# Expert 0's first-layer weights assembled by DMA from the pair's common product, and the gate logits placed ahead of the first products of 384 columns

**Trace summary.** How to read it: one execution, slowest core, us unless ns; L and a number is a source line. 1 busy time by engine, 2 the same in 40 slices (tenths; PEclk the granted TensorE clock), 3 DMA queues, 4 the chain that set the end, 5 groups by cost and what they waited for, 6 DMA issues and landing times.

```text
span 974.8 us, 19467 instructions
## 1 busy us (share of the span) xinstructions
PE 962.1 (99%) x7347; PEld 903.8 (93%) x7347; DVE 521.6 (54%) x1068; ACT 350.8 (36%) x753; POOL 176.2 (18%) x162
## 2 busy tenths in 40 slices
PE   8989999999999999999999999999999999999998
PEld 5778866689999999999999999999999999999997
DVE  6898855246554444444444444444444444444444
ACT  4776641223333333333333333333333333333332
POOL 5787731320043000300030003000300030000000
PEclk9999999999999999999999999999999999999999
DMA  6779899960002000200020002000200010000111
GB/s 190 217 226 253 251 283 400 322 188 1 1 2 76 1 0 0 77 1 0 0 75 0 0 0 75 0 0 8 67 0 0 15 60 0 0 1 22 40 40 61
DMA packets 25551, 71.97 MB, mean 74 GB/s; under 512 B 3680, under 2 KB 10592, under 8 KB 23456
## 3 DMA queue, kind: packets, MB, share of 16 engines
q1 hardware_dynamic: 25216, 71.14, 23.6%
q10 hardware_dynamic: 288, 0.20, 0.1%
HBM read 63.72 MB, written 3.93 MB: 69 GB/s over the span
## 4 chain that ended last, share of the span: by engine, by line
PE 94%; DVE 3%; ACT 1%; issue 1%; ACTq 0%; POOL 0%; DMA 0%; DVEq 0%; POOLq 0%
PE bank L973 23%; PE bank L971 23%; PE bank L972 23%; PE bank L961 9%; PE bank L560 2%; PE bank L614 2%; PE bank L604 2%; PE bank L622 1%; PE bank L1224 1%; PE bank L547 1%; PE bank L1184 1%; PE bank L1203 1%; PE bank L532 1%; PE bank L575 1%; PE bank L1214 1%
## 5 line engine op out<-in xcount | busy, mean ns | idle before, releaser
L985 DVE SCALAR_TENSOR_TENSOR h_lo<-bank,h_hi 128x384 fp32r<-128x384 f32 x512 | 285.5, 558 | 365.7 <-ACT h_hi L980 365.3
L972 PE MATMUL bank<-w_lo,h_hi 128*128 128x320 f32 x1536 | 475.1, 309 | 0.0
L971 PE MATMUL bank<-w_hi,h_hi 128*128 128x320 f32 x1536 | 474.6, 309 | 0.0
L973 PE MATMUL bank<-w_hi,h_lo 128*128 128x320 f32 x1536 | 474.6, 309 | 0.0
L980 ACT ACTIVATE h_hi<-bank 128x384 fp32r<-128x384 f32 x512 | 251.3, 491 | 511.1 <-PE bank L961 511.1
L973 PEld LDWEIGHTS bank<-w_hi,h_lo 128*128 128x128 f32 x1536 | 288.7, 188 | 0.0
L971 PEld LDWEIGHTS bank<-w_hi,h_hi 128*128 128x128 f32 x1536 | 288.7, 188 | 0.0
L972 PEld LDWEIGHTS bank<-w_lo,h_hi 128*128 128x128 f32 x1536 | 288.7, 188 | 0.0
L961 PE MATMUL bank<-cT,a_buf 128*128 (+1 forms) x512 | 174.4, 341 | 0.0
L961 PEld LDWEIGHTS bank<-cT,a_buf 128*128 128x128 f32 x512 | 96.4, 188 | 4.0 <-issue 3.8
L1491 POOL CAST w_hi<-raw 128x2560 fp32r<-128x2560 f32 x6 | 14.0, 2326 | 452.3 <-DMA raw<-in_m_w 452.3
(11 more groups left out here) (181 smaller groups left out, 537.6 us busy)
## 6 DMA issues: line engine op xcount, KB each, us to landing
s_w<-in_s_w SPq DMA_DIRECT2D x8, 1280.0 KB, 14.2
raw<-in_m_w SPq DMA_DIRECT2D x8, 1280.0 KB, 5.8
nat<-in_nat SPq DMA_DIRECT2D x24, 372.0 KB, 6.4
s_w<-in_s_w SPq DMA_DIRECT2D x16, 512.0 KB, 8.3
m_w<-in_m_w SPq DMA_DIRECT2D x8, 1024.0 KB, 16.9
qk<-in_qk_t SPq DMA_DIRECT2D x48, 160.0 KB
x<-in_o_nat SPq DMA_DIRECT2D x6, 640.0 KB, 7.4
out<-acc SPq DMA_DIRECT2D x8, 480.0 KB, 2.8
```

What stands on the lines that cost most here:

```text
L971: pe.matmul(dst, h_hi[j % HBUF][:, cols], w2_hi[par][:, j, :], start=j == 0, stop=False)
L972: pe.matmul(dst, h_hi[j % HBUF][:, cols], w2_lo[par][:, j, :], start=False, stop=False)
L973: last = pe.matmul(dst, h_lo[j % HBUF][:, cols], w2_hi[par][:, j, :], start=False, stop=j == FJ - 1)
L985: dve.scalar_tensor_tensor(h_lo[j % HBUF][:, :], bank[6 + j % 2][:, 0:TB], 0.0, h_hi[j % HBUF][:, :].bitcast(F32), ALU.max, ALU.subtract). ...
```

**Timings so far.**

| what | value |
|---|---|
| median of the runs | 975.59 us |
| the profiled execution's own time | 976.47 us |
| its span in the trace | 974.8 us |
| TensorE busy (matmul) | 962.1 us, 99% of the span |
| VectorE, ScalarE, GpSimd busy | 521.6, 350.8, 176.2 us |
| start of the first `down` product of expert 0 | 190.81 us |
| share of DMA time in use, 180 to 183 us and 187 to 190.3 us | 1.02 and 1.01 |
| granted TensorE clock, 187 to 190.3, 190.3 to 193, 193 to 196 us | 0.89, 0.51, 1.00 |

**Reference program.**

```python
# first mixture: 32 slots
slot_out[e] = np.maximum(slot_input[e] @ w1[e], 0) @ w2[e]
x = c @ slot_out.reshape(32, 320)          # c: softmax of 3072 x 32
# second mixture
logits = x @ w_gate                        # 3072 x 8
P = np.exp(logits - logits.max())          # then 8 rounds of row and column sums
for e in range(8):
    out += P[:, e:e+1] * (np.maximum(x @ w1[e], 0) @ w2[e])
```

**Change tried.**

`first_a`, `round_first` and `low_first` are gone. `pair_a(0)` is moved ahead of the first block, and `a_buf[0]` is filled by eight DMAs out of `a_hi` and `a_lo`: the four with the rounded part are issued by ScalarE, the four with the rest by SyncE. The products that give the gate logits come ahead of the first two `up` products, with one `keep_busy` product between them. In the queue of SyncE the load of `raw[1]` and the wait for the rest part now come ahead of the weights of pairs 1 to 3. The loads of the output gate share two semaphores.

```diff
+    def load_half(eng, par, pair, half, name, rows=range(4)):
+        for row in rows:
+            part = (a_hi, a_hi, a_lo, a_lo)[row]
+            src = NSLOT * (2 * par + half)
+            eng.dma_start(a_buf[par][NSLOT * row:NSLOT * (row + 1), HALF * half:HALF * (half + 1)].bitcast(F32),
+                         part[src:src + NSLOT, bass.ds(pair, 1), :].rearrange("s a f -> s (a f)").bitcast(F32))\
+              .then_inc(sem(name), 16)
...
@@ middle_sp
         main_w1(0, 1, "m_w1_in0")
+        sp.dma_start(raw[1][:, :, :], m_w2[1]).then_inc(sem("raw_in1"), 16)
+        sp.wait_ge(sem("a_ready"), 1)
+        for half in range(2):
+            load_half(sp, 0, 0, half, f"a_first_in{half}", range(2, 4))
         for pair in range(1, NE // 2):
             sp.wait_ge(sem("second_done"), 2 * pair)
...
-        sp.dma_start(raw[1][:, :, :], m_w2[1]).then_inc(sem("raw_in1"), 16)
-        sp.wait_ge(sem("a_ready"), 1)
         load_a(sp, 1, 0)
...
@@ middle_act
         copy_c(3)
-        round_first(0)
         copy_c(4)
+        round_a(0)
+        act.wait_ge(sem("a_rounded"), 1)
+        for half in range(2):
+            load_half(act, 0, 0, half, f"a_first_in{half}", range(2))
         copy_c(5)
-        round_first(1)
...
@@ middle_pe
-        keep_busy(pe, 1, bank[4], 2)
         pe.wait_ge(sem("soT_ready"), 1)
         pe.wait_ge(sem("m_w1_in_first"), 48)
-        first_a(0)
+        turn_c(4)
+        pair_a(0)
+        turn_c(5)
...
-        turn_c(4)
-        turn_c(5)
-        first_a(1)
+        pe.wait_ge(sem("sg_split"), 2)
         pe.wait_ge(sem("cT_ready"), NG // 4)
-        pe.wait_ge(sem("a0_ready"), 1)
-        up(pe, 0, 0, 0, 0)
-        up(pe, 0, 0, 0, 1)
-        pe.wait_ge(sem("sg_split"), 2)
         for g in range(NG):
             last = pe.matmul(bank[5][:, g * NE:(g + 1) * NE], cT[:, g * P:(g + 1) * P], sg[:, :], start=True, stop=True)
         last.then_inc(sem("gate_logits"), 1)
-        pe.wait_ge(sem("a0_ready"), 2)
+        keep_busy(pe, 1, bank[0], 2)
+        pe.wait_ge(sem("a_first_in0"), A_LOADS)
+        up(pe, 0, 0, 0, 0)
+        up(pe, 0, 0, 0, 1)
         pe.wait_ge(sem("w2_split"), 1)
...
+            if n + 2 == HALF // P:
+                pe.wait_ge(sem("a_first_in1"), A_LOADS)
...
-            if j == 4 and tb < NE // 2:
+            if j == 4 and 1 <= tb < NE // 2:
                 pair_a(tb)
...
@@ middle_dve
-        low_first(0)
+        dve.wait_ge(sem("c_turned"), NG // 4)
+        low_a(0)
...
-        low_first(1)
```

More of the change, by code:

```diff
@@ L248, in load_o @@
             sp.dma_start(x[:, :, :].rearrange("p (b c) d -> p b c d", c=NC)[:, :, c, :],
-                         o_nat[:, :, c, :].rearrange("b p d -> p b d")).then_inc(sem(f"o_in{c}"), 16)
+                         o_nat[:, :, c, :].rearrange("b p d -> p b d")).then_inc(sem(f"o_in{c % 2}"), 16)
         def load_queries(i):
@@ L401, in open_gate @@
         def open_gate(i):
-            act.wait_ge(sem(f"o_in{i // B}"), 16)
+            act.wait_ge(sem(f"o_in{i // B % 2}"), 16 * (i // B // 2 + 1))
             o = x[:, tile_of(i), :]
@@ L928, in attention_dve @@
         dve.tensor_reduce(lmax[:, :], lmax4[:, :].rearrange("p (b s) -> p s b", s=NSLOT), AX.X, ALU.max).then_inc(sem("lmax_steps"), 1)
+    def load_half(eng, par, pair, half, name, rows=range(4)):
[5 more added lines that the diff above has]
+              .then_inc(sem(name), 16)
     def load_a(sp, par, pair):
         for half in range(2):
[L934 to L938, removed]
+            load_half(sp, par, pair, half, f"a_buf_in{par}_{half}")
     A_LOADS = 16 * 4
@@ L1097, in copy_c @@
             act.activation(cT[:, i * 4 * P:(i + 1) * 4 * P], bank[6 + i % 2][:, :], ACT.Copy).then_inc(sem("cT_ready"), 1)
-        def round_first(half):
-            act.wait_ge(sem("a0_done"), half + 1)
-            act.activation(a_buf[0][:, HALF * half:HALF * (half + 1)], bank[3 + half][:, :], ACT.Copy).then_inc(sem("a0_rounded"), 1)
         def round_a(pair):
@@ L1128, in middle_act @@
                    .then_inc(sem("prob_exp"), 1)
-            if j == 6 and tb < NE // 2:
+            if j == 6 and 1 <= tb < NE // 2:
                 round_a(tb)
@@ L1209, in middle_pe @@
         turn_c(3)
[L1211 to L1216, removed]
         def pair_a(pair):
@@ L1277, in middle_pe @@
                 pe.matmul(bank[3][:, P:P + 1], ones[0:1, :], gmax1[:, :], start=True, stop=True).then_inc(sem("gmax_spread"), 1)
-            if j == 4 and tb < NE // 2:
-                if tb >= 1:
-                    pe.wait_ge(sem("acc_done"), TPB * tb)
+            if j == 4 and 1 <= tb < NE // 2:
+                pe.wait_ge(sem("acc_done"), TPB * tb)
                 pair_a(tb)
@@ L1353, in middle_dve, with low_a @@
         low = slice(P // 2, P)
[L1355 to L1360, removed]
-        low_first(0)
+        def low_a(pair):
+            dve.wait_ge(sem("a_rounded"), pair + 1)
+            dve.tensor_tensor(a_lo[:, pair, :], a_bank(pair)[:, :], a_hi[:, pair, :].bitcast(F32), ALU.subtract)\
+               .then_inc(sem("a_ready"), 1)
+        dve.wait_ge(sem("c_turned"), NG // 4)
+        low_a(0)
         dve.wait_ge(sem("sg_done"), 1)
```

**Predicted.** TensorE, almost gapless from 190.8 us, was taken as the bound. A 2.7 us later first down product and a 2.71 us shorter block sum to about zero, plus perhaps 0.5 us for the clock: 976.0 us, range 973.5 to 979.5.

**Effect.** The kernel needs nearly the same time, 0.49% more.

The changed kernel takes 981.64 us (median of 12 runs, 979.05 to 990.59) against 976.87 us for the kernel before (median of 12). The ratio is 1.0049, with a 95% interval from 1.0031 to 1.0067: slower by 4.8 us, within 1%, and above the range of the prediction. The profiled execution took 980.25 us, with a span of 978.5 us against 974.8.

A forecast was written before the change was run, and what follows sets the result against it.

The forecast's parts named there:

- the term for the clock: Around the gate logits and first block, a somewhat longer TensorE stay at the lower clock adds perhaps 0.5 us.
- The chain: Before the first block, a longer series of steps starts the first down product near 193.5 us, 2.7 us later.
- a sum of about zero: The first down product's 2.7 us delay against a first block shorter by 2.71 us: about zero net.
- The rival mechanism: Before the first block, copies queue behind 1.3 MB raw weights, land near 195 us; time near 981 us; no chance given.

**Why the prediction was wrong.**

**The main cause.** The change makes the kernel slower mainly because TensorE, which had been busy without a gap, now waits ahead of the first block and then runs at 1.2 instead of 2.4 GHz for 10.2 us (190.9 to 201.1 us), where it did so for 3.4 us before (189.5 to 193.0). With the waits kept as long as they are and only filled with products that nobody reads, the granted clock stayed at 1.00 in this stretch. The section, from the last rows of c that are turned ahead of the change to the product of the second pair of experts, fell from 39.47 to 35.50 us (35.96 before the change), and the kernel took 978.70 us instead of 981.64. Over the timed runs the median of the mean granted clock is 0.998 before, 0.9925 after, and 0.997 with the waits filled. The other 2 us over the kernel before are not resolved: the interval with the waits filled, -0.03% to +0.41%, holds zero.

**The step that failed** is the term for the clock. The prediction had the mechanism, "a somewhat longer stay at the lower clock", and gave it 0.5 us. It measured 2.9 us. From the start of the logits to the second pair's product the changed kernel needs 29.38 us, and 25.28 us with the waits filled, so the lower clock costs it 4.1 us: the logits 3.76 instead of 2.81 us, the one product behind them that only keeps TensorE busy 1.06 instead of 0.54, and the first down products 0.27 instead of 0.15 each. The same stretch cost the kernel before about 1.2 us (eight down products at 0.27 instead of 0.15, an up product at 0.53 instead of 0.37). The difference is 2.9 us of the 3.5 us that the profile lost. The prediction had worked out the wait of 1.4 us for the weights and the late copy of cT, but priced every product behind them at the full clock.

The Trainium skill (TensorE: Matmul & The Clock Gate, Part 1) says that the throttled clock is the default and that activity releases it. The trace agrees: the lower clock ended at 201.1 us, while TensorE worked on the down products that had begun at 196.3 us, and with the waits filled it did not come in this stretch.

**The chain was nearly right.** The odd expert's weights landed at 182.4 us (predicted 182). The pair's product ended at 185.3 (184.7), the last copy of cT at 189.1 (188.4), behind four DMA issues of 0.61 to 0.62 us each on ScalarE (0.59). The logits thus began at 189.2 us, 0.8 us later than predicted. The copies of a landed 2.1 and 2.2 us after their issue and hid behind the logits, as predicted. The first down product started at 196.3 us instead of 193.5; most of that difference is again the clock. Without the clock the change would cost 0.6 to 0.7 us (3.5 less 2.9; with the waits filled 35.50 us, against 35.96 less 1.2), where the prediction had a sum of about zero: the 2.71 us product that leaves the first block pays for most of the longer chain, not all.

**The rival mechanism** of the prediction, that the copies queue behind raw weights and land near 195 us, named a time near the one measured (981 us), by luck: the copies had landed by about 191.3 us, and the first up product, which needs them, started no earlier than 193.5 us, right behind the product ahead of it.

**Which waits matter.** TensorE waits for the odd expert's weights (1.5 us), for the last copy of cT (2.8 us) and, behind the first up products, for their rounding (0.9 us). Putting the last copy of cT ahead of ScalarE's DMA issues took 2.2 us off the chain, and the kernel took 976.92 us, the same as before within the interval (-0.05% to +0.26%), but in its trace TensorE still ran at the lower clock for 10.2 us. So the loss can also be avoided by shortening the chain, with the clock stretch still there. That the median fell by 4.7 us and not by 2.2 is not explained: the early landing of the weights gave 1.6 us in the profiled execution, and the timed runs have no trace. Putting the logits back behind the first up products alone left the kernel at 981.29 us. So the place of the logits was not the cause by itself. Which of the three waits must be filled to keep the clock up was not separated.

**The chances were right, the range was not.** The time moved by less than 1%, which had 0.97. The measured median lies 5.6 us over the forecast of 976.0 us, and the clock term alone, 2.4 us more than forecast, would still have fitted below the top of the range, 979.5 us. The longer chain added 0.6 us. The kernel before measured 976.87 us over 12 runs, 1.3 us above the median of three that the prediction started from. The remaining 1.3 us are what the medians lost beyond the section of the profiled execution (4.8 against 3.5 us); no trace shows where.

**What to carry to other kernels.**

When a change puts new waits of one or two microseconds ahead of a dense stretch of matmuls, price not only the waits but the products behind them at the lower clock; the granted clock by stretch of the kernel before shows what its shortest such stretch already costs. A wait that cannot be removed can be filled with products that nobody reads, if no needed product is held up by them: here that took 4.0 us off a section of 39.5 us. In a run where the awaited weights landed early, the same filling held the product that needed them back by 1.3 us. DMA issues take the issuing engine's time (2.54 us for four here), so put what TensorE waits for ahead of them: with that order alone the kernel took 976.92 instead of 981.64 us.

**What the runs showed of the hardware that was not expected.**

- The load of 1 MB behind which the pair's product waits took 13.3, 13.7, 15.26, 15.38 and 17.46 us from issue to landing in five profiled executions of the same queue order, and where nothing filled the wait, TensorE waited for it between not at all and 3.7 us. The changed kernel's runs spread from 979.05 to 990.59 us, and the slowest had the lowest mean clock (0.985 against 0.993 in the fastest).
- The clock fell in different places for much the same work: 1.7 us into the logits behind a wait of 2.8 us, 1.2 us into them behind one of 0.5 us, and not at all in the section with every wait of the changed kernel filled. In the kernel before it fell about 2 us into the logits, although TensorE had been busy without a gap (9.60 of 9.60 us from 179.9 to 189.5 us). So the waits lengthen the stretch, but are not needed for the fall. The Trainium skill (TensorE: Matmul & The Clock Gate, "HAM oscillation — how this bites in real kernels") puts the falls that it describes down to idle gaps of TensorE. The run with every wait filled agrees; the falls behind the 0.5 us wait and in the kernel before do not, and why the clock fell there stays open.
- A VectorE operation on SBUF operands took 3.33 us instead of 0.36 while a GpSimd operation ran from 211.18 to 216.92 us; it ended at 217.14. The Trainium skill (SBUF — State Buffer, "SBUF: two separate sides") says that these engines share a pair of ports under an exclusive lock, held for a whole instruction. The trace fits that, since both operations read SBUF; no run here took the GpSimd operation away to show it.
